# Dense products with a moving operand of 256 columns instead of 384 or 512

**Profiler page.** The page is one execution under the profiler, slowest core; times in us unless marked ns, Lnnn a source line. Parts: engine busy times, 40 slices in busy tenths (PEclk is TensorE's granted clock), DMA queues, the critical chain, the costliest instruction groups (busy, mean ns, idle before and its releaser), DMA issues.

```text
span 504.5 us, 8625 instructions
## 1 busy us (share of the span) xinstructions
PE 496.1 (98%) x3424; PEld 462.4 (92%) x3424; DVE 292.3 (58%) x656; ACT 213.1 (42%) x417; POOL 53.2 (11%) x69
## 2 busy tenths in 40 slices
PE   8899999999999999999999999999999999999997
PEld 7679999999999999999999999999889889989987
DVE  5776654655445245577886896886644643652501
ACT  6575532442334154263432433465644632551410
POOL 6694410301000000500000000000000000000000
PEclk9999999999999999999999999999999999999999
DMA  8998433112022021142312221122010010001001
GB/s 271 331 274 274 122 112 135 43 44 84 2 84 83 1 85 43 45 161 86 126 42 85 85 83 43 46 81 83 1 42 22 1 43 21 1 21 43 0 1 62
DMA packets 13128, 40.54 MB, mean 80 GB/s; under 512 B 1728, under 2 KB 2240, under 8 KB 13088
## 3 DMA queue, kind: packets, MB, share of 16 engines
q1 hardware_dynamic: 12656, 39.20, 24.0%
q10 hardware_dynamic: 432, 0.79, 0.4%
HBM read 36.84 MB, written 3.15 MB: 79 GB/s over the span
## 4 chain that ended last, share of the span: by engine, by line
PE 89%; DMA 5%; DVE 2%; POOL 1%; issue 1%; ACT 1%; SPq 0%; ACTq 0%; POOLq 0%; DVEq 0%
PE ps L994 87%; DMA V<-in_V 3%; DMA wraw<-in_w 2%; PE ps L1049 1%; DMA vT<-in_vT 1%; PE ps L997 1%; POOL Vs L410 1%; DVE m2a_lo L828 0%; ACT m2a_hi L579 0%; DVE s_sum L869 0%; POOL vwin L426 0%; ACT w_hi L579 0%; DVE yT L814 0%; ACT P L498 0%; DVE vsum L696 0%
## 5 line engine op out<-in xcount | busy, mean ns | idle before, releaser
L994 PE MATMUL ps<-h_hi,w_hi 128*128 128x384 f32 x256 | 87.2, 341 | 0.8 <-DVE yT L814 0.8
L994 PE MATMUL ps<-h_hi,w_lo 128*128 128x384 f32 x256 | 85.9, 335 | 0.0
L994 PE MATMUL ps<-h_lo,w_hi 128*128 128x384 f32 x256 | 85.9, 335 | 0.0
L994 PE MATMUL ps<-u_hi,w_hi 128*128 128x384 f32 x184 | 63.3, 344 | 0.0
L994 PE MATMUL ps<-u_hi,w_lo 128*128 128x384 f32 x184 | 61.7, 336 | 0.0
L994 PE MATMUL ps<-u_lo,w_hi 128*128 128x384 f32 x184 | 61.7, 335 | 0.0
L994 PEld LDWEIGHTS ps<-h_hi,w_hi 128*128 128x128 f32 x256 | 48.0, 188 | 2.6 <-issue 1.5
L994 PEld LDWEIGHTS ps<-h_lo,w_hi 128*128 128x128 f32 x256 | 48.1, 188 | 0.0
L994 PEld LDWEIGHTS ps<-h_hi,w_lo 128*128 128x128 f32 x256 | 48.0, 188 | 0.0
L562 ACT ACTIVATE h_hi<-ps 128x384 fp32r<-128x384 f32 x40 | 19.6, 491 | 62.7 <-PE ps L994 62.6
L809 DVE SCALAR_TENSOR_TENSOR h_lo<-ps,h_hi 128x384 fp32r<-128x384 f32 x40 | 22.3, 557 | 40.1 <-ACT h_hi L562 39.9
(11 more groups left out here) (132 smaller groups left out, 938.4 us busy)
## 6 DMA issues: line engine op xcount, KB each, us to landing
wraw<-in_w SPq DMA_DIRECT2D x42, 512.0 KB, 3.5
vwin<-in_vw SPq DMA_DIRECT2D x7, 580.5 KB, 10.9
kT<-in_kT SPq DMA_DIRECT2D x8, 400.0 KB, 8.2
vT<-in_vT SPq DMA_DIRECT2D x8, 384.0 KB, 10.1
out<-scratch SPq DMA_DIRECT2D x11, 256.0 KB, 2.0
qt<-in_qT SPq DMA_DIRECT2D x6, 384.0 KB, 10.1
vwin<-in_vw SPq DMA_DIRECT2D x1, 387.0 KB, 9.1
qt<-in_qT ACTq DMA_DIRECT2D x1, 384.0 KB, 7.1
```

What stands on the lines that cost most here:

```text
L994: return nc.tensor.matmul(o, lhsT, rhs, start=start, stop=stop)
```

**Starting point.**

| what | before |
|---|---|
| time, median of 3 | 506.36 us |
| profiled execution, span | 504.5 us |
| PE busy | 496.1 us, 98% of the span, 3424 instructions |
| PEld busy | 462.4 us, 92% |
| DVE busy | 292.3 us, 58% |
| ACT busy | 213.1 us, 42% |
| granted TensorE clock | 9 tenths or more in all 40 slices |
| chain that ended last | 89% on PE, 87% of it by the one line of matmuls L994 |
| matmuls of 384 columns, h with w | 3 x 256 |
| matmuls of 384 columns, u with w (some of them Strassen's) | 3 x 184 |
| matmuls of 384 columns, u with m2a (`k` of the last stage) | 3 x 128 |
| matmuls of 512 columns, m2b with h and with u | 3 x 88 and 3 x 48 |
| matmuls of 256 columns (the last group of the program) | 3 x 16 |
| VectorE on a 128x384 piece, on a 128x512 piece | 0.56 us, 0.69 us |

**Computes.**

```python
def _moe_ref(x, U, V, w_ch1, w_ch2):          # x: (2, 768, 512)
    xt = x.transpose(0, 2, 1)
    h = xt @ U @ V
    u = x + h.transpose(0, 2, 1)
    ch = np.maximum(u @ w_ch1, 0.0) @ w_ch2   # 512 -> 2048 -> 512
    return (u + ch).astype(np.float32)

def _moe2_ref(x, mu_k, mu_r, w_k, w_v, w_r):
    x_prev = np.concatenate([np.zeros((B, 1, D)), x[:, :-1, :]], axis=1)
    xk = mu_k * x + (1.0 - mu_k) * x_prev
    xr = mu_r * x + (1.0 - mu_r) * x_prev
    k = np.maximum(xk @ w_k, 0.0)             # 512 -> 1024
    v = k * k @ w_v                           # 1024 -> 512
    r = 1.0 / (1.0 + np.exp(-(xr @ w_r)))     # 512 -> 512
    return (r * v).astype(np.float32)
```

**Modification.** All dense products outside Strassen's take 256 columns at a time, and two of them share a PSUM bank, which is emptied by one instruction of each engine (512 elements a partition). For 768 tokens and four blocks of output channels a half-quarter has six groups of 24 matmuls instead of eight of 12. A group is either two output blocks at tokens 0 to 255, or one block at tokens 256 to 767. The dense groups take the banks 0 to 2 in turn. The last stage has six steps of 256 tokens, with four banks for `k`, two for `r` and two for `v`. The token mixing handles two channel blocks in one instruction where it can. Attention products of the second batch row now stand behind half groups, and the weight parts are taken at other groups. Core of the diff:

```diff
-BANK = [0, 1, 2] * 5 + [1]
+MOVE = 256
+NG = 6
+GQ = 2 * NG
+DENSE_BANKS = 3
+SLOT = 6
+STEPS = B * S // MOVE
-PARTS_B0 = [(2, "w2", 0), (4, "w2", 1), (9, "w1", 0), (11, "w1", 1)]
+PARTS_B0 = [(1, "w2", 0), (2, "w2", 1), (7, "w1", 0), (8, "w1", 1)]
-LATE_AT = [0, 1, 4, 5]
+LATE_AT = [1, 2]
+def halves(g):
+    return ((2 * g, 0), (2 * g + 1, 0)) if g < 2 else ((g - 2, MOVE), (g - 2, 2 * MOVE))
...
-            def split3(o, pairs):
+            def split3(o, pairs, first=True, final=True):
                 n = len(pairs)
                 for i, (ah, al, bh, bl) in enumerate(pairs):
-                    mm(o, ah, bh, i == 0, False)
+                    mm(o, ah, bh, first and i == 0, False)
                     mm(o, ah, bl, False, False)
-                    last = mm(o, al, bh, False, i == n - 1)
+                    last = mm(o, al, bh, False, final and i == n - 1)
...
             def quarter(b, Q):
-                D0 = 16 * Q
-                for g in range(16):
-                    s = D0 + g
-                    need(pe, drained, D0 + PREV[g] + 1)
-                    o = bank(BANK[g], CH)
...
+                for g in range(GQ):
+                    s = GQ * Q + g
+                    need(pe, drained, s - DENSE_BANKS + 1)
...
+                    if g == NG:
+                        pe.wait_ge(wlo_done, parts_before(b, Q) + 2)
+                        pe.wait_ge(drained, GQ * Q + 2)
+                    if g == NG + 2:
+                        pe.wait_ge(drained, GQ * Q + NG)
+                    for half in range(2):
+                        o = bank(s % DENSE_BANKS, MOVE, MOVE * half)
...
+                            f, t = halves(g)[half]
+                            a, w = slice(128 * f, 128 * f + 128), slice(t, t + MOVE)
+                            last = split3(o, [(w_hi[:, i, a], w_lo[:, i, a], u_hi[:, i, w], u_lo[:, i, w]) for i in range(DC)],
+                                          half == 0, half == 1)
...
-            for k in range(4):
-                pe.wait_ge(xs_lo, 8 * k + 4)
-                for f in range(8):
...
+            for k in range(STEPS):
+                pe.wait_ge(xs_lo, 4 * k + 2)
+                for j in range(4):
+                    if k > 0:
+                        pe.wait_ge(kk_done, 4 * (k - 1) + j + 1)
...
+                    for half in range(2):
+                        f = 2 * j + half
+                        a = slice(128 * f, 128 * f + 128)
+                        last = split3(bank(K_BANK[j], MOVE, MOVE * half),
+                                      [(m2_row(True, d)[:, a], m2_row(False, d)[:, a], mixed_out(u_hi, d), mixed_out(u_lo, d))
+                                       for d in range(DC)], half == 0, half == 1)
+                    last.then_inc(g_done, 1)
...
             # VectorE, in quarter():
+                    if g < NG:
+                        dve.wait_ge(hhi_done, NG * Q + g + 1)
+                        nc.vector.scalar_tensor_tensor(out=of_group(h_lo, g), in0=acc_of(s % DENSE_BANKS, g), scalar=0.0,
+                                                       in1=of_group(h_hi, g).bitcast(f32), op0=ALU.max, op1=ALU.subtract)\
+                            .then_inc(drained, 1)
```

More of the change, by code:

```diff
@@ L29 @@
 MASKED = -8e9
-BANK = [0, 1, 2] * 5 + [1]
-PREV = [max([-1] + [j for j in range(g) if BANK[j] == BANK[g]]) for g in range(16)]
-PREV = [p if p >= 0 else max(j for j in range(16) if BANK[j] == BANK[g]) - 16 for g, p in enumerate(PREV)]
+MOVE = 256
[4 more added lines that the diff above has]
+STEPS = B * S // MOVE
+GS = 8
 PB, VB = 5, 6
@@ L182, in build @@
         gate_done, res_done = sem("gate_done"), sem("res_done")
-        out_done = [sem(f"out_done{j}") for j in range(3)]
+        out_done = [sem(f"out_done{j}") for j in range(2)]
         def spreads(p):
@@ L331, in _ @@
             out_rows = out.rearrange("b s c -> (b s) c")
[L332 to L344, removed]
+            for k in range(STEPS):
+                for t in range(2):
+                    sp.wait_ge(res_done, 2 * k + t + 1)
+                    r0 = MOVE * k + 128 * t
+                    if (k, t) == (STEPS - 1, 1):
+                        sp.dma_start(out_rows[r0:r0 + 128, 0:MOVE], res[:, t, 0:MOVE]).then_inc(out_done[t], 16)
+                        sp.wait_ge(res_done, 2 * STEPS + 1)
+                        sp.dma_start(out_rows[r0:r0 + 128, MOVE:C], res[:, t, MOVE:C]).then_inc(out_done[t], 16)
+                    else:
+                        sp.dma_start(out_rows[r0:r0 + 128, :], res[:, t, :]).then_inc(out_done[t], 16)
+            sp.wait_ge(out_done[0], 16 * STEPS)
+            sp.wait_ge(out_done[1], 16 * (STEPS + 1))
         @block.gpsimd
@@ L582, in quarter, with mix_scale, mix_high, mix_tokens @@
                         for c in range(2):
-                            if 0 <= s - XV_SLOT[c] - 1 < 2:
-                                for d in (0, 1) if s == XV_SLOT[c] + 1 else (2, 3):
+                            if 0 <= s - EVICT_AT[c] < 2:
+                                for d in (0, 1) if s == EVICT_AT[c] else (2, 3):
                                     evict_b1(c, d)
[L586 to L591, removed]
+                    if b == 1 and g in (2, 5):
+                        high_t((g - 2) // 3)
+                    if b == 1 and g in (9, 10):
+                        high_s(0, g - 9)
+            def mix_scale(b, c, i, n):
                 act.wait_ge(mu_ok, 1)
                 need(act, xs_lo, n - 1)
[L594 to L606, removed]
+                for p in (2 * i, 2 * i + 1):
+                    nc.scalar.activation(xa[:, i % 2, MOVE * (p % 2):MOVE * (p % 2) + MOVE], mixed_in(b, c, p)[0], ACT.Copy,
+                                         scale=mu[:, p // DC, 0, p % DC:p % DC + 1]).then_inc(xa_done, 1)
+            def mix_high(i, n):
+                act.wait_ge(xm_done, 2 * n + 2)
+                nc.scalar.activation(mixed_out(u_hi, 2 * i, 2), xa[:, i % 2, :], ACT.Copy).then_inc(xs_hi, 1)
+            def mix_tokens(k, i0):
+                b, c = divmod(k, 3)
+                mix_scale(b, c, i0, 4 * k + i0)
+                mix_scale(b, c, i0 + 1, 4 * k + i0 + 1)
+                mix_high(i0, 4 * k + i0)
+                mix_high(i0 + 1, 4 * k + i0 + 1)
             def high_t(i):
@@ L649, in fast_quarter @@
                 else:
[L650 to L656, removed]
+                    for i in range(5):
+                        if i < 4:
+                            mix_scale(0, 0, i, i)
+                        if i > 0:
+                            mix_high(i - 1, i - 1)
+                        if i < 4:
+                            high_part(Q, 2 + i, "m2", i)
             for Q in range(NQ):
@@ L662, in _ @@
                 fast_quarter(Q)
-            for k in range(4):
-                b, c = divmod(k, 2)
-                for f in range(8):
[L667 to L680, removed]
+            for k in range(STEPS):
+                for j in range(4):
+                    if k == 0 and j in LATE_AT:
+                        high_part(7, 6 + LATE_AT.index(j), "m2", 4 + LATE_AT.index(j))
+                    act.wait_ge(g_done, GS * k + j + 1)
+                    nc.scalar.activation(relu_t[:, j % 2, :], bank(K_BANK[j]), ACT.Relu).then_inc(relu_done, 1)
+                    act.wait_ge(kk_done, 4 * k + j + 1)
+                    nc.scalar.activation(squared(h_hi, 2 * j, 2), kk_t[:, j % 2, :], ACT.Copy).then_inc(kkhi_done, 1)
+                if k < STEPS - 1:
+                    mix_tokens(k + 1, 0)
+                for t in range(2):
+                    act.wait_ge(g_done, GS * k + 4 + t + 1)
+                    need(act, res_done, 2 * (k - 1) + t + 1)
+                    nc.scalar.activation(gate[:, t, :], bank(R_BANK + t), ACT.Sigmoid).then_inc(gate_done, 1)
+                if k < STEPS - 1:
+                    mix_tokens(k + 1, 2)
         @block.vector
@@ L799, in quarter @@
             def quarter(b, Q, parts):
-                D0 = 16 * Q
-                for g in range(16):
-                    s = D0 + g
+                for g in range(GQ):
+                    s = GQ * Q + g
                     dve.wait_ge(dense_done, s + 1)
[L804 to L810, removed]
-                    else:
-                        c, d = divmod(g - 8, DC)
+                    if g < NG:
+                        dve.wait_ge(hhi_done, NG * Q + g + 1)
+                        nc.vector.scalar_tensor_tensor(out=of_group(h_lo, g), in0=acc_of(s % DENSE_BANKS, g), scalar=0.0,
+                                                       in1=of_group(h_hi, g).bitcast(f32), op0=ALU.max, op1=ALU.subtract)\
+                            .then_inc(drained, 1)
+                    else:
+                        if b == 1 and g == NG:
+                            dve.wait_ge(t_step, 4)
@@ L917, in fast_quarter @@
                 for j in range(2):
-                    low_relu(6 + j, summed("c22", 2 * q + j), 3, 2 * q + j, h22_done)
```

(189 more changed lines are left out.)

222 lines of the change are left out of this document (94 added, 128 removed).

**Effect.** New time over old: 1.0054, so slower.

The changed kernel took 509.06 us (median of 20 runs, 506.49 to 510.39) beside 506.04 us for the kernel before (20 runs, 505.08 to 508.48). The ratio is 1.0054, with a 95% interval of 1.0043 to 1.0065: slower by half a per cent, where 500.1 us was forecast.

A forecast was written before the change was run, and what follows sets the result against it. TensorE was taken to bound the kernel; 5.7 us from 384-column and 1.0 us from 512-column matmuls gave 6.7 us off, against about 0.5 us of mostly hidden waits: 500.1 us from 506.04, range 498.3 to 503.0.

The forecast's parts named there:

- TensorE bounds the kernel, and the change is worth what it does to the distance between matmul starts: Wherever the change acts: TensorE busy all 70.00 us between 130 and 200, so only the distance between matmul starts counts.
- 256-column matmuls start 113.2 ns apart: Dense products outside Strassen's: three matmuls of 256 columns (339.6 ns) replace two of 384 (346.6 ns).
- the 6.7 us that the sum had: Gain on TensorE's path outside Strassen's: 5.7 us from replacing 384-column matmuls and 1.0 us from replacing 512-column ones.
- New small waits cost about 0.5 us: Six last-stage turns instead of four, and handovers waiting for banks drained 0.13 us more slowly: about 0.5 us, mostly hidden.
- The way to the slower side: Last stage's six steps and three Strassen quarters: 9 waits of 1 us eat the gain, ending at 509 us; slower 0.06.
- VectorE and ScalarE are off the path: Both have about half their time or more to spare, so fewer, wider drains relieve them but give nothing.

**Why the prediction was wrong.**

The forecast was 500.1 us, the measured time 509.06 us beside 506.04 us.

1. *TensorE bounds the kernel, and the change is worth what it does to the distance between matmul starts.* The first half held: PE was busy all 70 us between 130 and 200 us in both traces, and the products' stretches followed the distances. The second half left out that the change also moves the work that the other engines do between the groups of TensorE.

2. *256-column matmuls start 113.2 ns apart.* This is the term that was mis-sized. The number came from one stream of 48 at the end of the kernel before. After the change, some 1440 of 3250 distances were about 117.8 ns and the rest 113.3; the excess is 6.4 us, and it takes away nearly all of the 6.7 us that the sum had. With 117.8 ns three matmuls of 256 columns take 353.4 ns, more than the 346.6 of two of 384. Which of the two a stream gets was the same in five traces of kernels with the same order of matmuls. One matmul of 384 columns, added ahead of a stream of 288 at 117.8 ns, brought all but the first few distances to 113.3 ns. Four such matmuls, added ahead of slow streams of the first mixer, shortened its first part by 1.6 us in all, as the count of distances gives it: the pace is time of the kernel. In the Trainium skill, the page "TensorE: Matmul & The Clock Gate", section "Back-to-back issue gap", gives the isolated gap as N / 2.4 + 2.5 ns; as an estimate from it, 256 columns would start 109.2 ns apart. The traces have 113.3 and 117.8, so the measurement decides. The same section of the Trainium skill also says that in a stream of weight load and matmul pairs the spacing is set by both; no run here isolates the weight load.

3. *New small waits cost about 0.5 us.* This is the step that failed, and it turned the sign. The way to the slower side was said to be nine waits of 1 us, one in each of the six steps of the last stage and one at each of the three Strassen quarters. Eight of them did not come: the last stage had no wait between its steps, and the later two Strassen quarters none. At the first Strassen quarter one of 2.9 us came, and for another reason than a second wait. That this way also ended at 509 us, as the measurement did, is luck. The sums of weights that the Strassen products need are made from the last two of eight parts of the weights. These parts (512 KB each) are loaded into two slots in turn; a slot is free when ScalarE has split off the high and VectorE the low part. The change had put splits, token sums and drains in an order that freed the slots later: the last load began at 231.84 us instead of 230.30 and took 4.90 instead of 4.13, and the low part of the sums (`s_lo`) was complete at 245.7 us instead of 243.0. Behind the wait the clock was at 1.2 GHz for part of the next 6 us, worth some 1.7 us more. With the parts split one group sooner, the token sums behind them and the low parts of the sums one group sooner, the kernel took 504.81 us instead of 509.06, 0.9966 of the kernel before, and nothing but this stretch of the trace changed. With the low parts of the sums alone one group sooner it took 508.38 us and waited 1.9 us. **The main cause of the slowdown is this late chain of weight parts**, 4.8 us in the trace, of which the wait made 2.9 and the clock 1.7.

4. *VectorE and ScalarE are off the path.* True of their load (56% and 42% busy), not of their order. An engine idle for half the time still ended last in the one place where its turn came late. The profile before had the signs: the chain that ended last went through the DMA of the raw weights (`wraw`, 2% of the span) and VectorE's `s_sum`. It ended in a wait of TensorE already then, 0.8 us at 240.35 us for a bank that VectorE emptied behind `s_sum`. The prediction did not follow this chain.

Added up: 6.7 us forecast less 6.4 us for the longer distances leaves about 0.3 us, and the old wait of 0.8 us is gone; the 4.8 us of the chain turn that into a loss of 3.7, and the two spans differ by 3.9. By medians the difference is 3.0 us, because the executions differ: in the changed kernel 15 of 20 showed a mean granted clock of 0.997 and had a median of 509.4 us, and the five at 1.000 one of 507.4 us. Open stays what sets the pace of the last stage's steps: taking away the waits by which a matmul there waits for two things left it as it was, and so did a wide matmul ahead of the second step or ahead of its `v` groups. Open is also what in TensorE makes the two paces, and whether the moved parts or the moved token sums did more for the repair.

**What to carry to other kernels.**

A cost per instruction taken from one short stream is a sample: look at the same width in as many places as the trace has, and give the step a range, before multiplying it by thousands. When a kernel's groups are cut anew, every piece of work that is pinned to a group number moves with them; follow each chain that ends at TensorE (here raw slot, split, load, split, sums, low part) and compare its end with its deadline, above all where the engine is said to be idle. And count a wait of TensorE of a few microseconds at more than its length, since the clock behind it may be lower.

**What the runs showed of the hardware.**

- Streams of equal matmuls have more than one steady pace at the full granted clock: 113.3 and 117.8 ns at 256 columns; 173.3, 174.7 and 176.7 ns at 384; only 228.9 at 512. A stream kept its pace for up to 384 matmuls while the other engines' work changed beside it, and a matmul of 384 columns added ahead of it changed it in the first mixer (one in one run, four in another) and did not in two places of the last stage. The pattern was the same, group by group, in the five traces of kernels that had TensorE's matmuls in the same order.
- TensorE's clock: after waits of 2.4, 2.6 and 2.9 us in different executions it fell to 1.2 GHz for a while; after 1.9 us, seen twice, it did not, and neither did it after 0.5 us.
- The same load of a weight part (512 KB) took 3.95 and 4.90 us in the chains of two kernels that are equal up to that point; TensorE's wait at the end of the chain was 1.9 us in the first and 2.9 in the second.
